# First attention jobs of a fused attention and two-MLP kernel: block means from half the loads, new orders on all engines

**Profile.** How to read it: one execution, slowest core, us unless ns; L and a number is a source line. 1 busy time by engine, 2 the same in 40 slices (tenths; PEclk the granted TensorE clock), 3 DMA queues, 4 the chain that set the end, 5 groups by cost and what they waited for, 6 DMA issues and landing times.

```text
span 604.4 us, 10731 instructions
## 1 busy us (share of the span) xinstructions
PE 597.3 (99%) x3969; PEld 560.0 (93%) x3969; DVE 428.9 (71%) x977; ACT 299.4 (50%) x742; POOL 197.0 (33%) x221
## 2 busy tenths in 40 slices
PE   8999999999999999999999999999999999999997
PEld 7799999999999999999999989989899898998996
DVE  3857668667756575554555898878878798787875
ACT  3955554433214322222343776566655766566564
POOL 5575577000000000001323583434434344343441
PEclk9999999999999999999999999999999999999999
DMA  8999877323221220012444100001000100001001
GB/s 202 210 221 211 214 122 131 58 43 66 47 35 36 42 52 0 1 36 72 140 139 134 40 1 2 1 1 53 1 2 1 53 2 0 1 0 54 2 0 52
DMA packets 96563, 37.43 MB, mean 62 GB/s; under 512 B 70960, under 2 KB 89920, under 8 KB 96320
## 3 DMA queue, kind: packets, MB, share of 16 engines
q1 hardware_dynamic: 96512, 36.76, 26.0%
HBM read 32.71 MB, written 3.15 MB: 59 GB/s over the span
## 4 chain that ended last, share of the span: by engine, by line
PE 85%; SPq 13%; issue 1%; DMA 0%; DVE 0%; ACT 0%
PE acc L1029 14%; PE acc L1031 14%; PE acc L1030 14%; PE hid L1029 10%; PE hid L1031 10%; PE hid L1030 10%; SPq L293 4%; PE att L1031 4%; PE att L1029 4%; PE att L1030 4%; SPq L401 2%; PE hid L1019 1%; SPq L366 1%; PE att L990 1%; PE att L997 1%
## 5 line engine op out<-in xcount | busy, mean ns | idle before, releaser
L1029 PE MATMUL hid<-x_hi,w_in_hi 128*128 128x384 f32 x384 | 129.8, 338 | 0.9 <-DVE g_lo L867 0.9
L1031 PE MATMUL hid<-x_hi,w_in_lo 128*128 128x384 f32 x384 | 129.6, 337 | 0.0
L1030 PE MATMUL hid<-x_lo,w_in_hi 128*128 128x384 f32 x384 | 128.9, 336 | 0.0
L562 POOL TENSOR_TENSOR w_out_lo<-w_out_raw,w_out_hi 128x512 fp32r<-128x512 f32 x32 | 41.3, 1292 | 211.6 <-ACT w_out_hi L593 211.1
L593 ACT ACTIVATE g_hi<-hid 128x384 fp32r<-128x384 f32 x96 | 48.2, 503 | 101.4 <-PE acc L1031 89.6
L583 POOL TENSOR_SCALAR qpart<-habs,ab 128x384 f32<-128x384 f32 x64 | 43.8, 684 | 141.6 <-ACT poly L747 141.0
L1029 PE MATMUL acc<-g_hi,w_out_hi 128*128 128x384 f32 x256 | 88.3, 345 | 0.0
L1030 PE MATMUL acc<-g_lo,w_out_hi 128*128 128x384 f32 x256 | 86.3, 337 | 0.0
L1031 PE MATMUL acc<-g_hi,w_out_lo 128*128 128x384 f32 x256 | 86.2, 337 | 0.0
L1031 PE MATMUL acc<-w_out_hi,g_lo 128*128 128x512 f32 x192 | 76.1, 396 | 0.0
L1030 PE MATMUL acc<-w_out_lo,g_hi 128*128 128x512 f32 x192 | 75.6, 394 | 0.0
(11 more groups left out here) (164 smaller groups left out, 1124.7 us busy)
## 6 DMA issues: line engine op xcount, KB each, us to landing
w_in_raw<-in_moe_w_in_dram SPq DMA_DIRECT2D x32, 256.0 KB, 4.3
w_out_raw<-in_moe_w_out_dram SPq DMA_DIRECT2D x16, 512.0 KB, 4.5
vw<-in_v_dram SPq DMA_DIRECT2D x32, 120.0 KB, 4.6
out_dram<-out_sb SPq DMA_DIRECT2D x12, 256.0 KB, 2.0
k_blk<-in_k_dram SPq DMA_DIRECT2D x46, 52.0 KB, 2.6
q_blk<-in_q_dram SPq DMA_DIRECT2D x48, 48.0 KB, 2.1
vs_raw<-in_v_dram SPq DMA_DIRECT2D x2, 768.0 KB, 7.9
k_raw<-in_k_dram SPq DMA_DIRECT2D x4, 208.0 KB
```

The costliest lines, as they stand in the source:

```text
L562: pool.tensor_tensor(w_out_lo[:, f, :], w_out_raw[:, f, :], w_out_hi[f][:, :].bitcast(F32), ALU.subtract).then_inc(pool_w_out, 1)
L1029: pe.matmul(dst, lhs[0], rhs[0], start=start, stop=False)
L1030: pe.matmul(dst, lhs[0], rhs[1], start=False, stop=False)
L1031: return pe.matmul(dst, lhs[1], rhs[0], start=False, stop=stop)
```

**Old kernel.**

| | us |
|---|---|
| median of 3 runs | 606.0 |
| lowest and highest run | 605.64, 608.45 |
| profiled execution, its own time | 606.12 |
| span of that execution | 604.4 |
| PE busy | 597.3 (99%) |
| DVE busy | 428.9 (71%) |
| ACT busy | 299.4 (50%) |
| POOL busy | 197.0 (33%) |

**Task.**

```python
k_sum = k.reshape(B, H, nb, block, D).max(axis=3)
v_sum = v.reshape(B, H, nb, block, D).mean(axis=3)
scores_l = scale * np.matmul(q, k.transpose(0, 1, 3, 2))
scores_s = scale * np.einsum('bhsd,bhnd->bhsn', q, k_sum) + np.log(block)
scores_all = np.concatenate([np.where(mask_l, scores_l, -1e9), scores_s], axis=-1)
a = softmax(scores_all)
x = np.matmul(a, np.concatenate([v, v_sum], axis=2))     # to (1536, 512)
g = np.maximum(x @ w_in1, 0.0) + alpha * np.minimum(x @ w_in1, 0.0)
h = (g @ w_out1) @ w_in2
g2 = (a0 + a1*h + a2*h*h + a3*h*h*h) / (1 + |b0|*|h| + |b1|*h*h + 1e-6)
out = g2 @ w_out2
```

**Patch.** Values for the means of the first jobs: the early loads now bring only the second half of the tokens (`CH:S`), four tokens to a partition row and not eight, so GpSimd folds twice and not three times. The twelve means of the first half come from the windows of values (`vw0`), which are loaded for PV anyway: six more products a job with a 24-column slice of the new table `early`, which accumulate with the old one, now 24 columns wide too. The windows and edges are loaded earlier for that. The means of all four jobs go to one bank, `att[1]`. TensorE opens with twelve products on a constant of ones, which wait for nothing, instead of five on the identity; later run-ups are fewer, the bridge is gone. GpSimd rounds tiles 0 and 1 of the first input weights, which ScalarE did. The lists of the first jobs are reordered on all engines, and the first quarter product of the MLP waits for one pair of heads, not two.

```diff
-    RT = 8
-    RP = S // RT
+    RT = 4
+    RP = CH // RT
+    NW = CH // BLOCK
...
-    FIRST_PE = [(0, KQ), (0, KX), (1, KQ), (0, SC), (1, KX), (1, SC), (2, KQ), (0, AV), (0, TR), (2, KX), (3, KQ),
-                (1, AV), (2, SC), (1, TR), (3, KX), (2, AV), (0, PV), (3, SC), (2, TR), (1, PV), (3, AV), (3, TR),
-                (2, PV), (3, PV), (0, HD), (0, HD), (0, HD), (0, HD), (1, HD), (1, HD), (1, HD), (1, HD)]
-    RUN_UP = {(0, KQ): 5, (0, KX): 3, (1, SC): 4, (0, AV): 3}
-    BRIDGE = {(3, TR): 5}
-    FIRST_ACT = [(0, KQ), (1, KQ), (0, SC), (2, KQ), (1, SC), (0, SU), (0, TR), (3, KQ), (1, SU), (1, TR), (2, SC),
-                 (2, SU), (0, PV), (2, TR), (3, SC), (0, WI), (3, SU), (3, TR), (1, PV), (2, PV), (1, WI), (3, PV),
-                 (2, WI), (0, WO)]
-    FIRST_DVE = [(0, KQ), (0, KX), (1, KQ), (1, KX), (0, SC), (1, SC), (0, NM), (2, KQ), (1, NM), (2, KX), (3, KQ),
-                 (2, SC), (3, KX), (2, NM), (3, SC), (0, PV), (3, NM), (1, PV), (2, PV), (3, PV)]
+    FIRST_PE = [(0, KQ), (0, KX), (1, KQ), (0, SC), (1, KX), (2, KQ), (1, SC), (0, TR), (2, KX), (0, AV), (3, KQ),
+                (2, SC), (1, TR), (1, AV), (3, KX), (0, PV), (2, AV), (3, SC), (2, TR), (1, PV), (3, AV), (2, PV),
+                (3, TR), (0, HD), (3, PV), (0, HD), (0, HD), (0, HD), (1, HD), (1, HD), (1, HD), (1, HD)]
+    RUN_UP = {(0, KX): 3, (1, SC): 2, (2, KX): 1}
+    FIRST_ACT = [(0, KQ), (1, KQ), (0, SC), (2, KQ), (0, TR), (1, SC), (3, KQ), (0, SU), (1, TR), (1, SU), (2, SC),
+                 (0, PV), (2, SU), (2, TR), (3, SC), (3, SU), (3, TR), (1, PV), (2, PV), (3, PV), (2, WI), (0, WO)]
+    FIRST_DVE = [(0, KQ), (0, KX), (1, KQ), (0, SC), (1, KX), (0, NM), (2, KQ), (1, SC), (2, KX), (1, NM),
+                 (3, KQ), (2, SC), (3, KX), (2, NM), (3, SC), (0, PV), (3, NM), (1, PV), (2, PV), (3, PV)]
...
-    avg = place("avg", [P, KU], offset=top - CH * 4)
+    avg = place("avg", [P, NB], offset=top - CH * 4)
+    early = place("early", [P, NB + NW - 2], offset=top - CH * 4 + 512)
...
-            return (acc[3] if j == 0 else att[1])[:, 0:P]
+            return att[1][:, 0:P]
...
-            return [att, hid, acc[0:2], acc[2:4]][j] if j < NPAIR else att
+            return [att, hid[::-1], acc[0:2], acc[2:4]][j] if j < NPAIR else att
...
-                sp.dma_start(v_all[p][0:RP, :, :], v[0, hs, :, :].rearrange("h (p t) d -> p h (t d)", t=RT)).then_inc(rest0_loaded[p], 16)
+                sp.dma_start(v_all[p][0:RP, :, :], v[0, hs, CH:S, :].rearrange("h (p t) d -> p h (t d)", t=RT)).then_inc(rest0_loaded[p], 16)
...
             first_q(1)
             first_kx(1)
             first_k(2)
+            first_q(2)
+            first_kx(2)
             first_rest(0)
-            first_kx(2)
-            first_q(2)
-            first_rest(1)
+            first_windows(0)
+            first_edges()
             first_k(3)
             first_q(3)
+            first_kx(3)
+            first_rest(1)
+            first_windows(1)
             first_rest(2)
-            first_kx(3)
-            first_windows(0)
-            first_edges()
+            first_windows(2)
+            load_w_in(0, 0)
             first_rest(3)
-            first_windows(1)
+            first_windows(3)
             sp.dma_start(alpha_rows[0:FT, :], alpha.rearrange("(f p) -> f p", p=P)).then_inc(alpha_loaded, 16)
-            load_w_in(0, 0)
-            first_windows(2)
-            first_windows(3)
             load_w_out(0, 0)
             load_w_in(0, 1)
             load_keys(4)
...
-            own = avg[0:RP, KW:KU]
-            pool.memset(avg[:, :], 0.0).then_inc(pool_avg, 1)
+            own = avg[0:RP, NW:NB]
+            two = early[0:KW, NW - 2:NW]
+            pool.memset(avg[:, :], 0.0)
+            pool.memset(early[:, :], 0.0).then_inc(pool_avg, 1)
-            pool.memset(own, 1.0 / BLOCK).then_inc(pool_avg, 1)
+            pool.memset(own, 1.0 / BLOCK)
+            pool.memset(two, 1.0 / BLOCK).then_inc(pool_avg, 1)
-                               pattern=[[-BLOCK // RT, NB]], channel_multiplier=1).then_inc(pool_avg, 1)
+                               pattern=[[-BLOCK // RT, NB - NW]], channel_multiplier=1)
+            pool.affine_select(out=two, in_=two, compare_op=ALU.is_ge, fill=0.0, base=-WINDOW,
+                               pattern=[[-BLOCK, 2]], channel_multiplier=1).then_inc(pool_avg, 1)
-                               pattern=[[BLOCK // RT, NB]], channel_multiplier=-1).then_inc(pool_avg, 1)
+                               pattern=[[BLOCK // RT, NB - NW]], channel_multiplier=-1)
+            pool.affine_select(out=two, in_=two, compare_op=ALU.is_ge, fill=0.0, base=WINDOW + BLOCK - 1,
+                               pattern=[[BLOCK, 2]], channel_multiplier=-1).then_inc(pool_avg, 1)
+            def first_w_in_high(f):
+                pool.tensor_copy(w_in_hi[f][:, :, :].rearrange("p k c -> p (k c)"),
+                                 w_in_raw[:, f, :, :].rearrange("p k c -> p (k c)")).then_inc(pool_hi, 1)
-                for n in range(3):
+                for n in range(2):
-                    pool.wait_ge(pool_sum, 3 * p + n + 1)
-            for p in range(NPAIR):
+                    pool.wait_ge(pool_sum, 2 * p + n + 1)
+            for p in range(NPAIR - 1):
+            pool.wait_ge(w_in_loaded[0], 16 * WG)
+            first_w_in_high(0)
+            add_tokens(NPAIR - 1)
...
-                pool.wait_ge(act_w_in, f + 1)
+                if f < WG:
+                    pool.wait_ge(pool_hi, f + 1)
+                else:
+                    pool.wait_ge(act_w_in, f - WG + 1)
...
+            first_w_in_high(1)
...
-                dve.wait_ge(act_w_in, FT + f + 1)
+                dve.wait_ge(act_w_in, FT - WG + f + 1)
...
-                    if j == 3:
-                        pe.wait_ge(act_su, 1)
...
-                    pe.wait_ge(pool_sum, 3 * (j + 1))
-                    if j == 1:
-                        pe.wait_ge(act_pt, 2)
-                    pe.matmul(means_of(j)[0:KU, :], avg[0:RP, :], v_all[p][0:RP, :, 0:D], start=True, stop=True).then_inc(pe_av, 1)
+                    else:
+                        pe.wait_ge(act_pt, 2)
+                        pe.wait_ge(pool_avg, 4)
+                    pe.wait_ge(edges0_loaded, 32)
+                    pe.wait_ge(v0_loaded[p], 32)
+                    for u in range(UNITS):
+                        first_block = NW - 2 - 2 * u
+                        pe.matmul(means_of(j)[KW:KU, :], early[0:KW, first_block:first_block + NB], vw0[0:KW, u, heads(p), :],
+                                  start=u == 0, stop=False)
+                    pe.wait_ge(pool_sum, 2 * (j + 1))
+                    pe.matmul(means_of(j)[KW:KU, :], avg[0:RP, :], v_all[p][0:RP, :, 0:D], start=False, stop=True).then_inc(pe_av, 1)
...
-                    pe.wait_ge(dve_x, max(pairs[-1] + 1, 2))
+                    pe.wait_ge(dve_x, max(pairs[-1] + 1, i + 1))
...
-            pe.wait_ge(pool_ready, 1)
+            ones = nc.const_aps.tensor(1.0, (P, P), F32)
+            for _ in range(12):
+                pe.matmul(acc[2][:, 0:P], ones, ones, start=True, stop=True)
-                for _ in range(BRIDGE.get((j, stage), 0)):
-                    pe.matmul(hid[1][:, 0:P], ident[:, :], ident[:, :], start=True, stop=True)
-                if (j, stage) == (2, PV):
+                if (j, stage) == (1, HD) and begun[1] == 1:
```

More of the change, by code:

```diff
@@ L212, in attention_two_mlps @@
         pool_made, pool_ready, pool_tree, pool_vs = sem("pool_made"), sem("pool_ready"), sem("pool_tree"), sem("pool_vs")
-        pool_w_in, pool_w_out, pool_qb, pool_q = sem("pool_w_in"), sem("pool_w_out"), sem("pool_qb"), sem("pool_q")
+        pool_hi, pool_w_in, pool_w_out, pool_qb, pool_q = sem("pool_hi"), sem("pool_w_in"), sem("pool_w_out"), sem("pool_qb"), sem("pool_q")
         def chunk(j):
```

**Predicted.** TensorE was to become the head's bound: 6.1 us of records less 2.3 gives 3.8, against perhaps 2 us idle, so about plus 2, less up to 1; 606.0 plus about 0.8 makes 606.8 us, range 604.6 to 609.0.

**Outcome.** The kernel needs nearly the same time, 0.45% more.

| | before | changed |
|---|---|---|
| median, us (20 runs each, same chip) | 605.67 | 608.25 |
| ratio, 95% interval | | 1.0045 [1.0031, 1.006] |
| median on a second chip, us (23 and 12 runs) | 606.37 | 607.98 |
| ratio there | | 1.0034 [1.0005, 1.0063] |
| span of the profiled execution, us | 604.4 | 610.9 |

The change makes the kernel 0.3 to 0.45% slower, by 1.6 us on one chip and 2.6 us on the other. Single executions of the kernel before are long as well (4 of 20 took 608.4 to 610.7 us). What is read of the first 40 us is not touched by it.

The account below looks back on a forecast made before the run.

Parts of the forecast that it names:

- That the bound moves from ScalarE to TensorE: Head, first 32 us: ScalarE alone would finish about 3 us earlier; TensorE, with 3.8 us more net, becomes the bound.
- Twelve more records a job at 0.128 us, 6.1 us in all: TensorE, means of the first jobs: fourteen records instead of two, 1.5 us more a job, 6.1 us in all.
- The earlier first exponentials: ScalarE's first exponentials, at 13.64 us, come some 1.5 us forward; with no starting wait, up to 1 us gained.
- The twelve products on ones, nothing to 2 us and without a term in the sum: TensorE's opening: 24 records, 5.8 us at opening pace, delaying first transposes by over 2 us; at later pace not at all.
- The other side, that ScalarE's 3 us come through, 603.8 us: Head: means' products cost well under 0.128 us a record, ScalarE's 3 us mostly come through, 603.8 us; no separate chance.
- The halved loads, counted as not what ends last: Transfers ahead of the first weights get shorter, but they are not what ends last; no size given.
- what the run-ups gave back: TensorE, run-ups and bridge behind the first run-up: 30 records shrink to 12, 2.3 us back.

Follow-up runs that it names:

- the changed kernel's second execution: The changed kernel run once more with nothing edited, on the second chip: 607.98 us, 1.0034 of the kernel before.

**Why the prediction was nearly right.**

Measured: 608.25 us after 605.67 (ratio 1.0045 [1.0031, 1.006]), and on a second chip 607.98 after 606.37. The forecast was 606.8 us, between 604.6 and 609.0, most likely within 0.5%. It had the mechanism and the side; its 0.8 us of loss are a half to a third of the 1.6 and 2.6 us measured.

The mark used below for the end of the head is the start of the third hidden tile of the first MLP: from there on the kernels before and after run alike up to 81 us.

**Main cause.** The change takes ScalarE's work in the first 32 us away and gives TensorE more, and TensorE becomes the bound. The six small products that make half of a job's means from the windows take 1.33 us for each of four jobs, in a stretch where TensorE is then busy for 19.5 of 19.7 us. With five of the six left out (and with them most of the first half's means, so it prices the products and is no kernel to use) the third tile began at 37.23 us instead of 38.77, where the first job's scores began at nearly the same time (9.67 and 9.82 us). The later transpose of alpha, the factors of the first MLP's negative parts, adds about 0.7 us. With five of the six left out and alpha's transpose back in its old place the kernel took 604.87 us against 607.98 for the changed one on the same chip, and 0.9955 [0.9928, 0.9982] of the kernel before; 2.1 of these 3.1 us are there at the third tile (36.67 and 38.77 us). The longer opening may add about 1 us more, which is less sure (below).

- **That the bound moves from ScalarE to TensorE: right.** Between the first exponential and the first MLP product ScalarE was busy for 18.25 of 18.45 us; in the changed kernel it is for 16.3 of 19.7, and TensorE for 19.5.
- **Twelve more records a job at 0.128 us, 6.1 us in all: right in kind, a little too much.** They run 0.111 us apart, 5.3 us in all. That this 0.8 us too much stands against alpha's 0.7 us, which was left out, is luck.
- **The earlier first exponentials, counted (with TensorE's start without a wait) as up to 1 us to the good: the step that failed.** They did come earlier by what was forecast: 1.90 us after the first job's scores in both executions of the changed kernel against 3.45 before, and the third job's scores 9.76 us after the first job's against 10.46 (the second job's means now stand behind them and not ahead). But TensorE is then without a pause up to the first MLP product (11.86 of 11.86 us busy from the third job's scores, 10.57 of 11.44 before), and at the third tile nothing of the lead is left: 28.95 us after the first scores against 26.86. A head start that ends in a queue on the new bound does not shorten that queue. No run took the earlier exponentials alone back, so this step rests on the traces.
- **Alpha: missing from the sum.** The diff moves a transpose of 0.23 us on TensorE from behind the third job's values to behind the first quarter of the second hidden tile. VectorE needs its result for the first hidden tile: it had it only at 37.19 us, about 1 us after that tile's end. With it put back alone, the stretch from the first scores to the third tile took 28.23 us instead of 28.95.
- **The twelve products on ones, nothing to 2 us and without a term in the sum: open, but hardly nothing.** They delayed the first transposes from 4.02 to between 5.15 and 6.25 us, but the transposes behind them then ran at the full pace. In six executions with this opening the first scores began at 9.67 to 11.01 us, on average 10.19 us: the same as in the one trace of the kernel before. Yet with six of the products instead of twelve, and nothing else edited, the kernel took 606.41 us, 0.56 us less than with alpha's transpose put back on the same chip, though that one needs 0.75 us less behind the first scores. Together these make about 1.3 us for six products fewer, an estimate from two medians and two traces.
- **The other side, that ScalarE's 3 us come through, 603.8 us: not there.** Even with five of the six products out and alpha back the third tile began only 0.38 us earlier than before (36.67 against 37.05), or 1.2 us counted from the first scores, and the median fell by 1.5 us (604.87 after 606.37). TensorE then waits 1.5 us in all for VectorE's probabilities and 0.5 us for `g_lo`.
- **The halved loads, counted as not what ends last: incomplete.** In the new load order they are needed. With whole values, the longer fold and one product a job, as before, but the new orders, the kernel took 610.2 us: TensorE waited up to 2.56 us for GpSimd's sums, and its granted clock fell to 0.50 for 12.8 us.

By the traces, the changed kernel's second execution was 1.72 us behind that of the kernel before at the third tile and 1.9 us at the end (spans 606.3 and 604.4 us), between the 1.6 and 2.6 us of the two medians. The forecast of 0.8 us left out alpha's 0.7, gave the opening no term and counted about 1 us for the early exponentials. The costs found are together more than the loss, since the rest of the change gains: with the products and alpha's place undone the kernel was 1.5 us ahead of the kernel before. What the single parts add up to on the clock is less sure than what the traces say: most were run on another chip than the changed kernel.

**What to carry to other kernels.**

When work is moved off the bounding engine, add up the new load of the engine that receives it and compare it with that engine's idle time in the same stretch, waits hidden inside records included: here 1.3 us of shown idle time met 5.3 us of new records, less what the run-ups gave back. A tiny instruction that is moved in an in-order queue is a change of its own: look for who waits for its result. An opening of idle products on TensorE is to be judged over several executions, by the first piece of real work behind all of it and by medians taken on one chip, not by one trace.

**What the runs showed of the hardware.**

**The opening is not the same twice.** The same 24 records on ones, begun at 0.85 us, gave way to the first transposes in six executions at 5.15, 5.30, 5.39, 5.44, 6.24 and 6.25 us; behind them the transposes ran at full pace in every one but for the first of them in one. The changed kernel's granted clock reads 1.00 from 0 to 6.25 us, so only the pace of records shows this: in the kernel before, weight loads for `k_raw` took 231 ns each (the median) at the first job and 137 ns at the later ones. The Trainium skill, page "TensorE: Matmul & The Clock Gate", part 1, says that how many products run at the slow clock at the start differs between runs of one kernel; the traces agree, with 1.1 us between the shortest and the longest.

**A VectorE copy waited out a GpSimd addition.** This is how the profiled execution of the changed kernel lost its microseconds near 88 us. GpSimd's, VectorE's and TensorE's timelines there, and the busy times by stretch:

```profile
88.23 2.34 POOL L552 TENSOR_TENSOR vs_raw<-vs_raw 96x1024 f32<-96x1024 f32 x1
```

```profile
88.70 1.96 DVE L804 COPY kt<-kmax 128x144 f32<-128x144 f32 x1
...
90.59 0.54 DVE L884 TENSOR_TENSOR g_lo<-hid,g_hi 128x384 fp32r<-128x384 f32 x1
...
91.28 0.41 PE L1051 MATMUL hid<-x_hi,w_in_hi 128*128 128x384 f32 x1 [2.72 <-DVE g_lo L884]
```

```profile
90.00:92.00 2.00, 0.72 (x3) 0.75 (x4) 1.97 (x4) 0.00 (x0) 1.85 (x2) 0.90 0.30 61
92.00:94.00 2.00, 2.00 (x7) 2.00 (x7) 0.81 (x2) 0.49 (x1) 1.75 (x4) 0.50 0.64 105
```

VectorE had first waited 3.72 us for keys. Its copy then began 0.47 us after GpSimd's addition and ended 0.09 us after it. In the kernel before the same copy took 0.53 us, and it too ended 0.09 us after a GpSimd operation that had begun before it, a shorter one on the weights:

```profile
84.30 1.30 POOL L557 TENSOR_TENSOR w_in_lo<-w_in_raw,w_in_hi 128x512 fp32r<-128x512 f32 x1
```

```profile
85.16 0.53 DVE L787 COPY kt<-kmax 128x144 f32<-128x144 f32 x1
```

In seven of the eight traces of this case the copy ended 0.08 to 0.10 us after the GpSimd operation under way when it began, and took 0.22 to 1.96 us for that. In the eighth, with five of the six small products left out and alpha's transpose put back, the two began within 0.03 us of each other: the copy took 0.19 us, and GpSimd's operation 1.39 us where the same ones beside it took 1.29. So in the changed kernel `g_lo` came late, TensorE stood for 2.72 us, and its granted clock fell to 0.50 (1.2 of 2.4 GHz). The Trainium skill, page "SBUF — State Buffer", section "Who interferes with whom", says that a VectorE copy can need the ports it shares with GpSimd, and that whoever comes second is blocked until the first has ended; the eight traces agree. No run here moved GpSimd's work away on purpose, so the cause rests on this agreement of times.

**A wait of 2.56 us was followed by 12.8 us at half the clock.** In the run with the means as before TensorE's granted clock was 1.00 up to 22.70 us, 0.89 to 25.59 and 0.50 from there to 38.35 us, with further waits of 0.99 and 1.59 us in between. Ahead of the fall, from 19.00 to 22.70 us, TensorE had been busy for 1.14 of 3.70 us.
